# Two-stage attention and MoE kernel: another order of the work where its two halves meet

**Trace summary.** How to read it: one execution, slowest core, us unless ns; L and a number is a source line. 1 busy time by engine, 2 the same in 40 slices (tenths; PEclk the granted TensorE clock), 3 DMA queues, 4 the chain that set the end, 5 groups by cost and what they waited for, 6 DMA issues and landing times.

```text
span 964.9 us, 14709 instructions
## 1 busy us (share of the span) xinstructions
PE 933.9 (97%) x4992; PEld 831.1 (86%) x4992; DVE 732.9 (76%) x1054; ACT 562.7 (58%) x922; POOL 266.0 (28%) x260
## 2 busy tenths in 40 slices
PE   3899999999999999999799999999999999999998
PEld 3688888888888888888699999999999999999997
DVE  7989899989999899976556677656775666765564
ACT  5656657657566566554555566546665556656453
POOL 2465576666665765731000000000000000000000
PEclk8799999999999999999899999999999999999999
DMA  7413454634653535435796544744345544364401
GB/s 276 153 66 115 147 204 137 217 110 145 221 178 132 193 137 189 154 98 164 280 316 194 141 117 123 230 139 120 111 129 179 180 110 129 111 192 114 117 12 65
DMA packets 106520, 148.18 MB, mean 154 GB/s; under 512 B 7408, under 2 KB 77040, under 8 KB 106480
## 3 DMA queue, kind: packets, MB, share of 16 engines
q1 hardware_dynamic: 106480, 147.69, 47.6%
HBM read 112.01 MB, written 35.65 MB: 153 GB/s over the span
## 4 chain that ended last, share of the span: by engine, by line
PE 79%; DVE 13%; issue 5%; ACT 2%; DMA 1%; POOL 0%; DVEq 0%; SPq 0%; ACTq 0%; POOLq 0%
PE bank L310 26%; PE bank L312 26%; PE bank L313 26%; DVE p_l L1065 2%; DVE q_l L1049 1%; PE bank L596 1%; DVE work L1115 1%; DVE p_m L1058 1%; DVE nmax L1109 1%; DVE x_l L1089 1%; DVE wo_out L1158 1%; DVE z_l L1142 1%; ACT x_h L749 1%; PE bank L619 1%; DVE work L1150 1%
## 5 line engine op out<-in xcount | busy, mean ns | idle before, releaser
L310 PE MATMUL bank<-yc_h,ring 128*128 128x384 f32 x448 | 152.3, 340 | 5.8 <-ACT e L872 2.5
L312 PE MATMUL bank<-yc_l,ring 128*128 128x384 f32 x448 | 152.2, 340 | 0.0
L313 PE MATMUL bank<-yc_h,ring 128*128 128x384 f32 x448 | 151.7, 339 | 0.0
L1185 DVE SCALAR_TENSOR_TENSOR gg<-turns,c 128x768 f32<-128x768 int32 x64 | 61.0, 953 | 65.2 <-ACT turns L816 65.2
L989 POOL TENSOR_TENSOR y_raw<-y_raw,t 128x768 f32<-128x768 f32 x4 | 7.4, 1854 | 367.9 <-DVE yc_l L1167 367.8
L816 ACT ACTIVATE turns<-c 128x768 int32<-128x768 f32 x64 | 54.2, 846 | 81.0 <-DVE c L1255 78.2
L822 ACT ACTIVATE gg<-gg 128x768 f32<-128x768 f32 x64 | 54.2, 847 | 80.0 <-DVE gg L1192 79.9
L310 PEld LDWEIGHTS bank<-yc_h,ring 128*128 128x128 f32 x448 | 84.7, 189 | 14.8 <-issue 7.4
L312 PEld LDWEIGHTS bank<-yc_l,ring 128*128 128x128 f32 x448 | 84.8, 189 | 7.1
L313 PEld LDWEIGHTS bank<-yc_h,ring 128*128 128x128 f32 x448 | 84.7, 189 | 0.0
L310 PE MATMUL bank<-w1i_h,x_h 128*128 128x512 f32 x192 | 80.1, 417 | 3.8 <-DVE x_l L1089 2.5
(11 more groups left out here) (129 smaller groups left out, 2489.5 us busy)
## 6 DMA issues: line engine op xcount, KB each, us to landing
ring<-w_split SPq DMA_DIRECT2D x224, 256.0 KB, 2.8
w_split<-w_out SPq DMA_DIRECT2D x16, 896.0 KB, 4.7
w2o_split<-wo_out SPq DMA_DIRECT2D x16, 512.0 KB, 4.1
w2o<-w2o_split SPq DMA_DIRECT2D x8, 1024.0 KB, 8.4
raw<-kT SPq DMA_DIRECT2D x24, 256.0 KB, 2.7
raw<-qT SPq DMA_DIRECT2D x24, 256.0 KB, 3.0
raw<-kn SPq DMA_DIRECT2D x24, 256.0 KB, 3.8
raw<-vn SPq DMA_DIRECT2D x24, 256.0 KB, 4.4
```

The lines of the kernel that those rows point to most:

```text
L310: eng.matmul(dst, ah, bh, start=first and i == 0, stop=False, skip_group_check=read_between)
L312: eng.matmul(dst, ah, bl, start=False, stop=False, skip_group_check=read_between)
L313: m = eng.matmul(dst, al, bh, start=False, stop=last_one and i == n - 1, skip_group_check=read_between)
L1185: dve.scalar_tensor_tensor(gg[:, r, :], turns[:, r, :], -TWO_PI_HI, flat(c_32[:, r, :, :]), ALU.mult, ALU.add)\
```

**Starting point.**

| what | value |
|---|---|
| time, median of 3 runs | 965.23 us (964.07 to 965.73) |
| profiled execution | 966.66 us, its span 964.9 us |
| TensorE busy | 933.9 us (97%), 4992 matmuls |
| VectorE, ScalarE, GpSimd busy | 732.9 us (76%), 562.7 us (58%), 266.0 us (28%) |
| mean granted TensorE clock | 0.986 of full speed |
| TensorE in the chain that ended last | 79% |

**Reference program.**

```python
def _attn_ref(q, k, v):                       # B, H, S, D = 4, 8, 768, 64
    for t in range(S):
        state = gamma * state + outer(k[:, :, t], v[:, :, t])
        y[:, :, t] = scale * (q[:, :, t] @ state)
def _moe_ref(x, w_in, w_out, g_ln):           # x: 3072 x 512, w_in: 512 x 1024
    h = x @ w_in
    e = np.exp(h - max(h)); sm = e / (sum(e) + 1e-09)
    solu = h * sm
    ln = (solu - mean(solu)) / np.sqrt(var(solu) + 1e-06) * g_ln
    return ln @ w_out                         # w_out: 1024 x 512
def _moe2_ref(x, w_in, w_out):                # w_in: 512 x 2048, w_out: 2048 x 512
    h = x @ w_in
    return (h * np.cos(h)) @ w_out
```

**Patch.** The tail's list of steps is written anew. Tile 22 and 23's steps `L2a`/`L2b` become four quarters `LA` to `LD`; the products P1 to P4 of j = 0 stand among these and the transposes, and P1 and P2 of j = 1 (`Q`) stand in the tail as well. `YC`, in which ScalarE makes the high and VectorE the low part of an operand of P, becomes two steps, `YH` and `YL`. A step `TBL` has ScalarE compute one sine of 128 values right after the last exponential. The last two results are copied out to `c_b` in place of `yt32`. `l4` of j = 0 starts in `FIRST_FILL` behind P5 of j = 1. The part of `w2o` for j = 0 lies at the end of `w2o` and is loaded earlier, the weights of j = 2 too. Two unused tensors, of 16 bytes and of 2624 bytes a partition, shift the first half's weights and `w2o`.

```diff
@@ -81,11 +81,13 @@
+FIRST_FILL = [[], [], [], [(LO, 0), (LO, 1)], [], [(LO, 2), (LO, 3)], [(LO, 4), (LO, 5)]]
+
...
         ("O0", 1), ("SH", 1), ("U", 2), ("PQ", 0), ("PN", 0),
-        ("L2a", 3), ("O1", 1), ("YT", 4), ("SL", 1), ("SQ", 2), ("L2b", 3), ("CEN", 2), ("WH", 0),
+        ("L2a", 3), ("O1", 1), ("YT", 4), ("SL", 1), ("SQ", 2), ("L2b", 3), ("CEN", 2), ("VAR", 2), ("WH", 0),
@@ -127,6 +129,7 @@
+            sb1("to_64_bytes", [128, 4])
@@ -141,7 +144,7 @@
-            mhalf = sb1("mhalf", [128, 1])
+            mhalf, warm = sb1("mhalf", [128, 1]), sb1("warm", [128, 1])
@@ -172,6 +175,7 @@
+            sb3("to_w2o", [128, 656])
@@ -181,6 +185,7 @@
+        yt_of = {NT - 2: c_b[:, 0:512], NT - 1: c_b[:, 512:1024]}
@@ -239,9 +244,8 @@
-        late = {(NT, "PL"): [("TA", 0)], (NT, "CEN"): [("YC", 0), ("YC", 1)],
-                (NT + 1, "T0"): [("YC", 2)], (NT + 1, "T1"): [("YC", 3)],
-                (NT + 1, "CEN"): [("YC", 4)]}
+        late = {"PL": [("TA", 0)],
+                "CEN": [("YH", P1), ("YH", P2), ("YL", P1), ("YL", P2)]}
@@ -264,15 +268,19 @@
-        for n in range(NT, NT + 2):
-            for name, behind in STEP:
-                if n - behind < NT and name not in ("WE", "WS", "WH", "WD"):
-                    tail.append((name, n - behind))
-                    tail += late.get((n, name), [])
+        for name, behind in STEP:
+            if behind and name not in ("WE", "WS", "WH", "WD"):
+                tail.append((name, NT - behind))
+                tail += late.get(name, [])
...
-        tail += [("P", P1), ("T0", last), ("YC", 5), ("P", P2), ("T1", last), ("YC", 6), ("P", P6),
-                 ("L2a", last), ("P", P5), ("YT", last - 1), ("P", P3), ("L2b", last), ("P", P7),
-                 ("YT", last), ("P", P4)]
+        tail += [("L1a", last), ("T0", last - 1), ("YH", P6), ("YL", P6), ("YH", P5), ("L1b", last),
+                 ("T1", last - 1), ("EX", last), ("P", P1), ("TBL", 0), ("LA", last - 1),
+                 ("U", last), ("CEN", last), ("P", P2), ("SQ", last), ("LB", last - 1),
+                 ("T0", last), ("YL", P5), ("VAR", last), ("YH", P3), ("P", P6), ("LC", last - 1),
+                 ("YH", P7), ("YT", last - 2), ("YL", P3), ("P", P5), ("YL", P7), ("LD", last - 1),
+                 ("T1", last), ("P", P3), ("LA", last), ("YH", P4), ("YL", P4), ("P", P7),
+                 ("LB", last), ("P", P4), ("YT", last - 1), ("LC", last), ("LD", last),
+                 ("Q", P1), ("YT", last), ("Q", P2)]
@@ -352,6 +360,14 @@
             return x.rearrange("p a t -> p (a t)")
+
+        def slot_of(j):
+
+            return 2 * ((j + NJ - 1) % NJ)
+
+        def done_in_tail(first, j, p):
+
+            return first and (j == 0 or j == 1 and p in (P1, P2))
@@ -387,9 +403,10 @@
             def store_yt(t):
+                src = yt_of.get(t, yt32) if isinstance(t, int) else yt32
...
                 sp.dma_start(y_scratch.rearrange("(k p) t -> p k t", k=KD)[
-                    :, :, bass.ds(t * C, C)], yt32.rearrange("p (k t) -> p k t", k=KD))\
+                    :, :, bass.ds(t * C, C)], src.rearrange("p (k t) -> p k t", k=KD))\
@@ -476,7 +493,7 @@
-                sp.dma_start(w2o[:, j:NF:NJ, :, :].bitcast(F32).rearrange("p r h n -> p r (h n)"),
+                sp.dma_start(w2o[:, slot_of(j):slot_of(j) + 2, :, :].bitcast(F32).rearrange("p r h n -> p r (h n)"),
@@ -487,7 +504,7 @@
             def superblock(i, first, more):
-                for j in range(NJ):
+                for j in range(1 if first else 0, NJ):
@@ -507,12 +524,14 @@
             load_split(0, 1)
+            load_w2o(0)
             store_yt(NT - 3)
+            load_split(0, 2)
...
             sp.wait_ge(y_stored, 16 * NT)
-            load_w2o(0)
             load_w2o(1)
+            load_w2o(2)
@@ -588,10 +607,15 @@
                     if g == 0:
-                        wait(pe, ytc_done, b, t - 2)
+                        if isinstance(b, int) and t == NT - 1:
+                            wait(pe, zl_done, b, t - 1, 2, 1)
+                        else:
+                            wait(pe, ytc_done, b, t - 2)
...
                         wait(pe, zl_done, b, t, 2, 0)
+                        if isinstance(b, int) and t == NT - 1:
+                            wait(pe, ytc_done, b, NT - 3)
@@ -609,9 +633,21 @@
                         second_half(range(6, 8), False, True).then_inc(l2_done, 1)
+                elif name in ("LA", "LB", "LC", "LD"):
+                    q = ("LA", "LB", "LC", "LD").index(name)
+                    if q == 0:
+                        wait(pe, y_done, b, t - 1)
+                    wait(pe, zl_done, b, t, 2, q // 2)
+                    m = second_half(range(2 * q, 2 * q + 2), q == 0, q == 3)
+                    if q == 3:
+                        m.then_inc(l2_done, 1)
...
                         wait(pe, ytc_done, b, t - 1)
+                    elif isinstance(b, int) and t == NT - 2:
+                        wait(pe, zl_done, b, NT - 1, 2, 1)
+                    elif isinstance(b, int) and t == NT - 3:
+                        wait(pe, zl_done, b, NT - 1, 2, 0)
@@ -621,6 +657,8 @@
                     l3(0, 0, t)
+                elif name == "Q":
+                    l3(0, 1, t)
@@ -673,7 +711,8 @@
                 m = products(pe, ps_out[:, t, :], [
-                    (h[:, cols], l[:, cols], w2o[:, f, 0, :], w2o[:, f, 1, :])],
+                    (h[:, cols], l[:, cols], w2o[:, slot_of(j) + r, 0, :],
+                     w2o[:, slot_of(j) + r, 1, :])],
@@ -682,7 +721,7 @@
-                for r, t in FILL[p]:
+                for r, t in (FIRST_FILL if first and j == 1 else FILL)[p]:
@@ -693,9 +732,9 @@
                     for p in range(7):
-                        if not (first and j == 0):
+                        if not done_in_tail(first, j, p):
                             l3(i, j, p)
-                        fill(i, j, p, first)
+                            fill(i, j, p, first)
@@ -772,7 +811,7 @@
                         .then_inc(zh_done, 1)
-                elif name == "L2b":
+                elif name in ("L2b", "LD"):
@@ -789,10 +828,14 @@
                     act.copy(wo_out[:, 0, :], wo_raw[:, :]).then_inc(wo_hi, 1)
-                elif name == "YC":
+                elif name == "TBL":
+                    act.activation(warm[:, :], mhalf[:, :], ACT.Sin)
+                elif name == "YH":
...
                     slot(0, 0, t, True)
+                elif name == "Q":
+                    slot(0, 1, t, True)
@@ -866,10 +909,13 @@
                 elif p == P5:
-                    before(g_hi, i, j, HI, first)
+                    if not (first and j == 1):
+                        before(g_hi, i, j, HI, first)
...
                     act.copy(e_5[:, :], ps_y2).then_inc(e5_done, 1)
+                    if first and j == 1:
+                        g_hi(i, 0, HI)
@@ -891,22 +937,22 @@
                 else:
-                    begin = first and j == 0
-                    if not begin:
+                    copy_first = first and j == 1
+                    if not copy_first:
...
                     at(act, p_done[P4], i, j)
-                    if not begin:
-                        at(act, g_done[HI], i, j - 1)
+                    at(act, g_done[HI], i, j - 1)
                     act.copy(c_32[:, HI, 0, :], ps_x).then_inc(c21_done, 1)
-                    if begin:
+                    if copy_first:
...
             def superblock(i, first):
-                for j in range(1 if first else 0, NJ):
+                for j in range(NJ):
                     for p in range(7):
-                        slot(i, j, p, first)
+                        if not done_in_tail(first, j, p):
+                            slot(i, j, p, first)
@@ -959,7 +1005,7 @@
                     subtract(n_l[:, par, :], raw[:, par, 2, :], n_h[:, par, :]).then_inc(n_lo, 1)
-                elif name == "CEN":
+                elif name == "VAR":
@@ -982,7 +1028,7 @@
                     y_sums(0)
-                elif name == "YC" and t == P2:
+                elif name == "YL" and t == P2:
@@ -1145,6 +1192,10 @@
                     wait(dve, yt_done, b, t)
+                    if isinstance(b, int) and t in yt_of:
+                        wait(dve, t_done, b, NT - 1, 2, 1)
+                        dve.tensor_copy(yt_of[t], ps_t[:, :]).then_inc(ytc_done, 1)
+                        return
@@ -1157,10 +1208,12 @@
                                       ALU.subtract).then_inc(wo_lo, 1)
-                elif name == "YC":
+                elif name == "YL":
...
                     slot(0, 0, t, True)
+                elif name == "Q":
+                    slot(0, 1, t, True)
```

**After the run.** The kernel now needs 0.59% less time.

| | before | after |
|---|---|---|
| time, median of 4 runs each | 964.65 us (963.86 to 965.73) | 958.91 us (958.30 to 959.87) |
| ratio, 95% interval | | 0.9941 (0.9923 to 0.9958) |
| profiled execution, its span | 966.66 us, 964.9 us | 958.30 us, 956.5 us |
| TensorE busy | 933.9 us | 931.4 us |

What follows compares the result with a forecast made beforehand. TensorE was taken to bound both halves, leaving only the seam to gain: 965.2 us less 8.6 us (8.1 us idle time and clock, 0.5 us smaller waits) plus 1.0 us new waits gave 957.6 us, range 954.5 to 961.5 us.

Steps and rivals of the forecast that it cites:

- TensorE bounds the kernel, and only the seam can move: Both halves: TensorE busy all 100.00 us from 500 to 600 us at clock 1.00, so only the seam could shorten.
- The idle time and the lower clock come back, 8.1 us and 0.5 us of smaller waits: Seam: nearly all 8.1 us of idle time and lowered clock returns, plus some 0.5 us of waits ahead of 460 us.
- the 6.1 us in the sum: Idle part of the seam's gain: 5.63 us idle of 20 us, plus some 0.5 us of smaller waits before 460 us.
- its 2.5 us: Seam's last two stretches: clock granted at 0.59 and 0.73 costs an estimated 2.5 us more.
- New waits of about 1 us: Seam: last tile's first transposes just behind VectorE's centring, and closely following last copies, take back an allowed 1 us.
- The shift of the weights is worth nothing: Both halves' weights: shift priced at nothing, since no row shows a product waiting for where its operand lies.
- The early table load takes 1.28 us out of the gate's chain: First gate's chain at the seam: a 1.28 us table load stands in it, and the change loads the table earlier.
- the named cause: Seam: little TensorE work during the first gate; the longest wait, 2.24 us, ends with a copy behind the gate's work.

**Why the prediction was right in direction and size, and where its steps missed.**

The main cause of the 5.7 us is that the last second products and transposes of the first half now stand between the first products of the second half. Before, TensorE had little else to do while the first gate (sums, turns, sine, square) ran through VectorE and ScalarE; it idled for 6.4 us in seven waits, and its granted clock fell in the longest of them. The same work, from the last first-layer product to the first product of j = 2 (the seam), took 43.34 us and now takes 33.03 us. With the early start of `w2o`'s products taken back (and `w2o` at a faster place) it took 33.87 us, so the order of the steps, and not that start, brings most of it. Against this gain of 10.3 us stands a loss of 2.8 us in the second half, from 479.21 to 481.98 us, which comes from the new place of `w2o` in SBUF.

- *TensorE bounds the kernel, and only the seam can move.* The first half of the step held: after the change the profile shows TensorE busy for all 33.00 us of the window over the seam. The second half of it failed, see the fourth point.
- *The idle time and the lower clock come back, 8.1 us and 0.5 us of smaller waits.* The mechanism was right, and the term too small: 6.39 us of idle time and 3.91 us of busy time went, 10.3 us. The idle time is near the 6.1 us in the sum. So is the clock near its 2.5 us: in the 16 steps from one product to the next behind the last wait, those of ring products take 0.32 us, not 0.17 us, and those of `w2o` 0.42 us, not 0.23 us, which makes an estimated 2.6 us. What the sum lacked is the rest of the busy time, some 1.3 us. The rows show where at least a part of it lies: at a wait the products no longer overlap. The one before it runs out its listed 0.34 us, where the next would otherwise start after 0.17 us, and the first product behind the wait is followed only after 0.26 us (461.54, 462.53 and 462.79 us). That is up to 0.25 us at each of seven waits, an estimate of 1.7 us at most. What TensorE did before the clock fell: it waited 1.63, 0.80 and 2.24 us in the stretch from 464.9 to 472.1 us. The granted clock was 1.00 until 470.5 us, within the third wait, and 0.50 from 471.0 to 477.5 us, the lower of the two levels (1.2 and 2.4 GHz). With the same old order and only `w2o` moved, it fell after waits of 1.67, 0.82 and 2.22 us, but stayed low for a shorter time, with a mean of 0.96 over the seam in place of 0.92; so the term itself varies by 1 us. The Trainium skill, "TensorE: Matmul & The Clock Gate", section "HAM oscillation — how this bites in real kernels", describes such a loss, idle gaps that return the array to its lower clock; here the trace shows it once at the old seam, and not at all at the new one.
- *New waits of about 1 us.* Nearly nothing of it came: the profile lists no wait from 440 to 500 us, and one product starts some 0.1 us late, behind a sum on VectorE that ends at 462.32 us. The low part of the first gate was complete 0.43 us ahead of its first product, so the order has little room. With the low-part products of `w2o` put back to their old steps (and `w2o` at a faster place) one listed wait of 0.66 us appears and the seam is 33.87 us in place of 32.96 us.
- *The shift of the weights is worth nothing.* This is the step that failed. For the first half it holds: without the 16 bytes the changed kernel took 958.54 us, and its last six tiles took 105.52 us with and without them. For `w2o` it doesn't: moved by 2624 bytes in the kernel before, and nothing else, it made that kernel 3.0 us slower (968.07 against 965.12 us), and moved to 2048 or 2560 bytes in the changed kernel it made that 955.87 and 956.30 us. In the changed kernel that is 2.65 us of the second half by the traces. The reason given was that no row shows a product waiting for where its operand lies. But all rows stood for one place, and a row of the old place can't show what another place costs. The step should have left open what moving the operand of 1152 products costs.
- *The early table load takes 1.28 us out of the gate's chain.* It was part of the named cause, and it is worth nothing in the new order: without it the kernel took 958.67 us and the seam 33.00 us, as ScalarE then loads the table while its first sine waits for VectorE. In the old order the load, 1.28 us at 462.41 us, did stand in the chain, as ScalarE worked without a gap from there to the copy that ended the wait of 1.63 us; what it cost there was not tried. The reordering itself gave ScalarE 3.1 us of free time ahead of that sine. The Trainium skill, "ScalarE: Activation LUTs", section "What ACT_TABLE_LOAD costs", gives about 1283 ns for the load and 1380 ns for a drain, some 2.66 us for each switch. The load agrees with the 1.28 us of the row; a drain of that length doesn't show, as in the old order the load starts 0.02 us behind the end of the copy before it (462.39 us), and the sine 0.01 us behind the load (463.70 us).

So the direction was foreseen for the right reason, but that the sum of 957.6 us lay only 1.3 us under the median was luck, because errors cancelled: the seam gave 10.3 us in the profiled executions, not 7.6 us, and the second half took 2.8 us back, which the sum didn't have. By these traces the gain would be 7.5 us, and 6.6 us if the old seam is taken at the 42.39 us of the other execution; by the medians it is 5.7 us with an interval from about 4.0 to 7.4 us. With `w2o` at a faster place the medians give 9.2 us. Of the 8.4 us between the two profiled spans 0.8 us lie in the first half, where the granted clock from 24 to 62 us was 0.82 in the one and 0.91 in the other; the kernel before with only `w2o` moved had 0.91 there too, so that is hardly the change's.

**What to carry to other kernels.**

Where two stages meet, count TensorE's idle time and the slower products behind it, and put the old stage's last work between the new stage's first products: here that returned 10.3 us of a seam of 43.3 us, 0.9 us of them by starting the next product of the new stage earlier. When a change moves a tensor that a saturated TensorE streams, compare the spacing of its products from the same point to the same point, not the busy time, and try another place or two: 64 bytes were worth 2.6 us. Before you move a table load to an earlier place, look whether the engine has idle time ahead of the first use.

**What the runs showed of the hardware.**

The pace of saturated products depends on where their operand lies. With `w2o` moved from its old place by 0, 2048 or 2560 bytes a partition, all multiples of 512, one product with `w2o` starts 227.4 to 227.5 ns after the other and ring products follow each other after 175.6 to 175.9 ns; at 2624 bytes, 64 more, it is 231.4 to 232.3 ns, and the ring products, whose operands did not move, go faster, at 173.7 to 174.2 ns. The eight kernels fall into these two groups, and the stretch from the first product of j = 2 to the last product is 479.2 to 479.3 us or 481.9 to 482.0 us in them, whatever the order of the tail. I had expected neither the size nor that a neighbour's pace moves against it. The slow group holds a single place, so that the pace repeats with a short period (128, 256 or 512 bytes) is likely but not shown, and whether the distance to another tensor counts wasn't tried. The mechanism stays open.

The Trainium skill, "TensorE: Matmul & The Clock Gate", section "Back-to-back issue gap", puts the gap of an isolated product of 512 columns at N / 2.4 + 2.5 ns, some 216 ns, and the spacing in a stream of weight loads and products at some 131 ns. Here, in a stream of float32r products with a weight load of 188 ns for each, it is 227.4 ns at best, slower than both, and the measurement decides.

Moving the first half's weights by 16 bytes changed the pattern within a tile (means from 65 to 430 us: from a product with `w1o_h` to one with `w1o_l` it is 228.1 ns before, 231.5 ns in the changed kernel and 228.8 ns in the changed kernel without the 16 bytes; from `w1i_h` to attention's products 226.5, 234.3 and 226.2 ns), but not the tile's length.
